# Listing the tokens of each expert by one-hot products and gathering their rows, in place of 48 scatters and a table in memory

### What does this kernel compute?

```python
def _moe2_ref(x, w_gate, w_noise, noise, w1, w2):        # x: 3072 x 512, 8 experts, hidden width 1024
    logits = x @ w_gate
    noisy_logits = logits + np.log1p(np.exp(x @ w_noise)) * noise
    top2 = np.argpartition(-noisy_logits, 2, axis=1)[:, :2]
    top2_l = np.take_along_axis(noisy_logits, top2, axis=1)
    top2_w = np.exp(top2_l - top2_l.max(-1, keepdims=True))
    top2_w /= top2_w.sum(-1, keepdims=True) + 1e-09
    out = np.zeros((N, D), dtype=np.float32)
    for e in range(E):
        for k in range(2):
            mask = top2[:, k] == e
            h = np.maximum(x[mask] @ w1[e], 0.0)
            out[mask] += top2_w[mask, k, None] * (h @ w2[e])
    return out.astype(np.float32)
```

### Which lines change?

The broadcast write of the table, the 48 scatters and the two reads are gone. The entries are stored in their natural order by one transfer (slot_rows, with 128 spare rows behind them). To find which entry belongs in each place, VectorE makes 16-bit one-hots of each entry's column and tile, ScalarE and VectorE make a product of the tile's one-hot with the partition's number and with the entry's number, and TensorE sums them over 48 matmuls in two pairs of groups around first_layer(6). VectorE turns the sums to row numbers, and GpSimd gathers 128 rows by an indirect DMA for each tile: eight tiles before the loop, and then tile i+8 behind the add of tile i. G's halves are scaled before the first expert's second-layer weights instead of after them, Gs has another layout with longer runs, and its 16 transfers are issued by SyncE and ScalarE, eight each. The last first-layer weights (expert 7) load behind the first second-layer weights instead of ahead of them. Semaphore declarations and a few moved waits are left out here.

```diff
@@ -45,7 +45,7 @@
     mv_h = mem_v.rearrange("b h m d -> (b h) m d")
-    table = nc.dram_tensor("slot_table", [TILES * P, ROW], F32, kind="Internal").ap()
+    slot_rows = nc.dram_tensor("slot_rows", [2 * N + P, ROW], F32, kind="Internal").ap()
@@ -71,6 +71,9 @@
         stat = sb("stat", [P, 64])
+        iota16 = sb("iota16", [P, P], F16)
+        entry16 = sb("entry16", [P, NT * 2, 2], F16)
+        pid = sb("pid", [P, 2])
         ps = ctx.enter_context(nc.psum_tensor("ps", [P, 8, 512], F32))
@@ -154,7 +157,22 @@
         sclG = stat[:, E:2 * E]
-        posi = zeros[:, 0:2 * NT].bitcast(I32).rearrange("p (k t) -> p k t", k=2)
+        ENT = 2 * NT
+        LP = 4
+        PER = ENT // LP
+        IDS = 56
+        posi = zeros[:, 0:ENT].bitcast(I32)
+        slot_row = zeros[:, 184:184 + IDS].bitcast(I32)
+        posf = small[:, 448:448 + ENT]
+        tile_i, col_i = [small[:, 496 + ENT * i:496 + ENT * (i + 1)].bitcast(I32) for i in range(2)]
+        tile16, col16 = [small[:, ENT * i:ENT * (i + 1)].bitcast(F16).rearrange("p (j s) -> p j s", s=2)
+                         for i in range(2)]
+        empty = small[:, 96:96 + IDS]
+        row_f = small[:, 160:160 + IDS]
+        in_col = at(0, 0, ENT * P // 2).bitcast(F16).rearrange("p (j c) -> p j c", c=P)
+        in_tile = at(2, 0, ENT * IDS // 2).bitcast(F16).rearrange("p (j i) -> p j i", i=IDS)
+        marks = at(2, ENT * IDS // 2, ENT * IDS).bitcast(F16).rearrange("p (j a i) -> p j a i", a=2, i=IDS)
         te, real = [zeros[:, 64 + 56 * i:120 + 56 * i].bitcast(I32) for i in range(2)]
@@ -170,7 +188,7 @@
-        Gs = at(10, 0, SLOT).bitcast(F16).rearrange("p (e n) -> p e n", e=E)
+        Gs = at(10, 0, SLOT).bitcast(F16).rearrange("p (j e n) -> p j e n", j=4, e=E)
@@ -414,7 +438,7 @@
                 load_a(n)
-            for e in range(E):
+            def load_b(e):
                 if e < 7:
@@ -424,30 +448,29 @@
                 e = sp.value_load(perm[0:1, k:k + 1], min_val=0, max_val=E - 1)
-                sp.dma_start(at(k + 1 if k < E - 1 else 9, 0, SLOT).rearrange("p (c n) -> p c n", c=FT),
+                sp.dma_start(at(k + 1, 0, SLOT).rearrange("p (c n) -> p c n", c=FT),
                              w2b[bass.ds(e, 1)].rearrange("o (c p) n -> p (o c) n", p=P)
...
+            for e in range(E - 1):
+                load_b(e)
             sp.wait_ge(perm_ready, 1)
-            for k in range(2):
-                used_a(9 + k)
-                load_w2(k)
+            used_a(9)
+            load_w2(0)
+            load_b(E - 1)
+            sp.wait_ge(listed, 1)
+            used_a(10)
+            load_w2(1)
             sp.wait_ge(w2_loaded[0], 16)
...
             sp.wait_ge(ghi_ready, E)
-            sp.wait_ge(glo_ready, E)
-            for r in range(4):
+            for r in (0, 2):
                 for j in range(4):
-                    sp.dma_start(Gs[r * Q:(r + 1) * Q, :, j * FQ:(j + 1) * FQ],
-                                 G16[j * Q:(j + 1) * Q, r % 2, :, :]).then_inc(gs_loaded, 16)
+                    sp.dma_start(Gs[r * Q:(r + 1) * Q, j].rearrange("p e n -> p (e n)"),
+                                 G16[j * Q:(j + 1) * Q, 0].rearrange("p e n -> p (e n)")).then_inc(gs_loaded, 16)
             sp.wait_ge(w2_loaded[1], 16)
             sp.sem_inc(w2_raw, 1)
-            sp.wait_ge(rows_scattered, 16 * 2 * NT)
-            for i, n, loaded in ((0, 4, table_loaded), (4, TILES - 4, table_rest)):
-                sp.dma_start(tab[:, i:i + n], table[i * P:(i + n) * P].rearrange("(i p) c -> p i c", p=P)
-                             ).then_inc(loaded, 16)
@@ -543,8 +566,18 @@
             pool.wait_ge(const_ready, 2)
-            pool.dma_start(table.rearrange("(i p) c -> p i c", p=P),
-                           trow[:, :].unsqueeze(1).to_broadcast([P, TILES, ROW])).then_inc(table_cleared, 16)
+            pool.dma_start(slot_rows[2 * N:2 * N + P], trow[:, :]).then_inc(spare_stored, 16)
+            pool.wait_ge(memv_spread, PAIRS)
+            nc.gpsimd.iota(iota16[:, :], [[1, P]], base=0, channel_multiplier=0,
+                           allow_small_or_imprecise_dtypes=True).then_inc(list_const, 1)
+            pool.wait_ge(list_const, 1)
+            nc.gpsimd.iota(entry16[:, :, :], [[1, ENT], [0, 2]], base=0, channel_multiplier=0,
+                           allow_small_or_imprecise_dtypes=True).then_inc(list_const, 1)
+            for n, base in enumerate((1, 2 * N + ENT)):
+                pool.wait_ge(list_const, n + 2)
+                nc.gpsimd.iota(pid[:, n:n + 1], [[0, 1]], base=base, channel_multiplier=1,
+                               allow_small_or_imprecise_dtypes=True).then_inc(list_const, 1)
@@ -556,14 +589,18 @@
-            pool.wait_ge(table_cleared, 16)
             pool.wait_ge(const_ready, 9)
-            for kk in range(2):
-                pool.wait_ge(rows_ready, kk + 1)
-                for t in range(NT):
-                    pool.indirect_dma_start(
-                        out=table, out_offset=bass.IndirectOffsetOnAxis(ap=posi[:, kk, t:t + 1], axis=0),
-                        in_=crow[:, t, kk, :], in_offset=None).then_inc(rows_scattered, 16)
+            pool.wait_ge(gates_placed, 1)
+            pool.dma_start(slot_rows[0:2 * N].rearrange("(p r) c -> p (r c)", p=P),
+                           crow.rearrange("p t k c -> p (t k c)")).then_inc(rows_stored, 16)
+            def gather(i):
+                if i:
+                    pool.wait_ge(gathered, i * 16)
+                pool.indirect_dma_start(
+                    out=tab[:, i, :], out_offset=None, in_=slot_rows,
+                    in_offset=bass.IndirectOffsetOnAxis(ap=slot_row[:, i:i + 1], axis=0)).then_inc(gathered, 16)
@@ -574,11 +611,17 @@
+            AHEAD = 8
+            pool.wait_ge(spare_stored, 16)
+            pool.wait_ge(rows_stored, 16)
+            pool.wait_ge(slot_row_ready, 1)
+            for i in range(AHEAD):
+                gather(i)
             pool.wait_ge(out_zeroed, 32)
-            pool.wait_ge(table_loaded, 16)
-            pool.wait_ge(table_rest, 16)
             for i in range(TILES):
                 add(i)
+                if i + AHEAD < TILES:
+                    gather(i + AHEAD)
             pool.wait_ge(added, 16 * TILES)
@@ -835,8 +878,26 @@
             mm(ps[:, 6, E:2 * E], allone[:, :], rt, start=True, stop=True).then_inc(ranks_done, 1)
-            for e in range(2, E):
+            def listing(n):
+                if n == 0:
+                    pe.wait_ge(entry_marked, 1)
+                    pe.wait_ge(part_marked, 1)
+                pe.wait_ge(in_col_ready, n + 1)
+                for j in range(n * PER, (n + 1) * PER):
+                    last = mm(ps[:, 2, 0:2 * IDS], in_col[:, j, :], marks[:, j].rearrange("p a i -> p (a i)"),
+                              start=(j == 0), stop=(j == ENT - 1))
+                if n == LP - 1:
+                    last.then_inc(listed, 1)
+            for e in range(2, 6):
                 first_layer(e)
+            listing(0)
+            listing(1)
+            first_layer(6)
+            listing(2)
+            listing(3)
+            first_layer(7)
@@ -853,7 +914,7 @@
                     last = mm(psH[par][:, c // 4, (c % 4) * P:(c % 4 + 1) * P],
-                              Gs[:, bass.ds(expert, 1), c * P:(c + 1) * P].rearrange("p o n -> p (o n)"),
+                              Gs[:, c // 2, bass.ds(expert, 1), c % 2 * P:(c % 2 + 1) * P].rearrange("p o n -> p (o n)"),
                               csT[par], start=True, stop=True)
@@ -1015,15 +1076,24 @@
-            for e in range(E):
+            def keep_g(e):
                 act.wait_ge(g_done, e + 1)
...
+            for e in range(3):
+                keep_g(e)
+            act.wait_ge(in_tile_ready, 1)
+            act.wait_ge(list_const, 4)
+            nc.scalar.activation(marks[:, :, 0], in_tile, ACT.Copy, scale=pid[:, 0:1]).then_inc(part_marked, 1)
+            for e in range(3, E):
+                keep_g(e)
...
                     act.wait_ge(c_spread, i - 1)
+                act.wait_ge(gathered, (i + 1) * 16)
                 nc.scalar.copy(cst[par].rearrange("p (a b s) -> p a b s", a=2, b=2),
@@ -1056,8 +1126,13 @@
                 last.then_inc(ghi_ready, 1)
-            act.wait_ge(table_loaded, 16)
+            act.wait_ge(glo_ready, E)
+            for r in (1, 3):
+                for j in range(4):
+                    act.dma_start(Gs[r * Q:(r + 1) * Q, j].rearrange("p e n -> p (e n)"),
+                                  G16[j * Q:(j + 1) * Q, 1].rearrange("p e n -> p (e n)")).then_inc(gs_loaded, 16)
+            act.wait_ge(te_ready, 1)
             place(0, 0, early=True)
@@ -1325,14 +1400,33 @@
             V.tensor_copy(crow[:, :, 0, NS], pair[:, 3, :])
-            V.tensor_tensor(crow[:, :, 1, NS], pair[:, 2, :], pair[:, 3, :], ALU.mult)
-            dve.wait_ge(out_zeroed, 32)
```

(63 more changed lines are left out.)

### Where does the old version spend its time?

How to read it: one execution, slowest core, us unless ns; L and a number is a source line. 1 busy time by engine, 2 the same in 40 slices (tenths; PEclk the granted TensorE clock), 3 DMA queues, 4 the chain that set the end, 5 groups by cost and what they waited for, 6 DMA issues and landing times.

```text
span 686.9 us, 15631 instructions
## 1 busy us (share of the span) xinstructions
PE 546.7 (80%) x5188; PEld 329.9 (48%) x5189; DVE 340.2 (50%) x575; ACT 255.8 (37%) x553; POOL 233.9 (34%) x191
## 2 busy tenths in 40 slices
PE   4788888885968866640049999999999999999992
PEld 3677777774725543310025544454545454544440
DVE  4466565663672216618216666666666666422220
ACT  2666566772311002100114444344444444444430
POOL 2465554445000000478713323332323232322221
PEclk9899898886989989775559999999999999999997
DMA  5699988732999999990544545455555553333332
GB/s 142 216 231 235 263 236 244 199 92 88 310 124 399 398 397 406 409 379 19 133 62 93 112 103 110 104 108 106 107 107 107 107 107 46 46 46 46 46 47 31
DMA packets 103142, 112.67 MB, mean 164 GB/s; under 512 B 40160, under 2 KB 69648, under 8 KB 103104
## 3 DMA queue, kind: packets, MB, share of 16 engines
q1 hardware_dynamic: 91664, 89.28, 41.2%
q0 software_dynamic: 11440, 22.87, 21.3%
HBM read 87.27 MB, written 22.76 MB: 160 GB/s over the span
## 4 chain that ended last, share of the span: by engine, by line
PE 71%; POOL 8%; issue 7%; DVE 4%; DMA 4%; ACT 3%; SPq 0%; ACTq 0%; POOLq 0%; DVEq 0%
PE ps L864 42%; POOL slot_table L564 7%; PE ps L624 4%; PE ps L855 4%; PE ps L620 4%; PE ps L608 3%; PE ps L651 3%; DMA arena<-in_moe_w_dram 3%; PE ps L688 2%; PE ps L794 2%; PE ps L765 2%; PE ps L637 1%; PE ps L734 1%; PE ps L699 1%; ACT arena L953 1%
## 5 line engine op out<-in xcount | busy, mean ns | idle before, releaser
L864 PE MATMUL ps<-arena 128*128 x1320 | 299.8, 381 | 4.0 <-issue 3.3
L864 PEld LDWEIGHTS ps<-arena 128*128 128x128 f16 x1320 | 125.9, 98 | 143.1 <-issue 10.5
L1435 DVE SCALAR_TENSOR_TENSOR arena<-ps,arena 128x1024 f16<-128x1024 f32 x55 | 67.3, 1224 | 166.0 <-ACT arena L1041 166.0
L1041 ACT ACTIVATE arena<-ps 128x512 f16<-128x512 f32 x110 | 59.7, 595 | 137.0 <-PE ps L855 137.0
L573 POOL DMA_INDIRECT out_dram<-arena x27 | 48.8, 1807 | 107.8 <-ACT arena L1053 68.2
L564 POOL DMA_INDIRECT slot_table<-arena,zeros x48 | 50.7, 1057 | 29.8 <-DVE zeros L1333 15.5
L573 POOL DMA_INDIRECT out_dram<-logits,arena x14 | 26.2, 1870 | 70.6 <-ACT logits L1053 51.8
L1370 DVE TENSOR_REDUCE stat<-arena 128x1 f32<-128x2048 f32 x16 | 36.3, 2276 | 18.8 <-SPq L436 18.8
L620 PE MATMUL ps<-arena 128*128 128x16 f32 (+1 forms) x192 | 26.4, 277 | 22.3 <-issue 16.8
L573 POOL DMA_INDIRECT out_dram<-comb,arena x14 | 23.6, 1682 | 53.1 <-DMA out_dram<-logits,arena 28.4
L620 PEld LDWEIGHTS ps<-arena 128*128 128x128 f32 x192 | 25.1, 209 | 26.4 <-issue 26.4
(11 more groups left out here) (222 smaller groups left out, 732.8 us busy)
## 6 DMA issues: line engine op xcount, KB each, us to landing
arena<-in_moe_w_dram SPq DMA_DIRECT2D x20, 2048.0 KB, 22.2
arena<-in_moe_w_dram SPq DMA_DIRECT2D x12, 1024.0 KB, 5.5
arena<-in_moe_w_dram SPq DMA_DIRECT2D x24, 512.0 KB, 3.2
out_dram<-zeros POOLq DMA_DIRECT2D x2, 3200.0 KB, 19.4
arena<-in_q_dram SPq DMA_DIRECT2D x16, 384.0 KB, 3.6
arena<-in_k_dram SPq DMA_DIRECT2D x16, 384.0 KB, 4.3
arena<-in_v_dram SPq DMA_DIRECT2D x32, 176.0 KB
arena<-arena SPq DMA_DIRECT2D x16, 128.0 KB, 3.0
```

Source lines behind the costliest of these rows:

```text
L864: last = mm(psY[par], hT[par][:, ph, c, :], W2[:, bass.ds(expert, 1), pw, c, :].rearrange("p o n -> p (o n)"), start=(c == 0 and ph == 0 a ...
L1041: nc.scalar.activation(hT[par][:, 0, 4 * n:4 * n + 4, :].rearrange("p c n -> p (c n)"), psH[par][:, n, :], ACT.Relu).then_inc(relu_act, 1)
L1435: V.scalar_tensor_tensor(out=hT[i % 2][:, 1].rearrange("p c n -> p (c n)"), in0=psH[i % 2].rearrange("p a n -> p (a n)"), scalar=0.0, in1= ...
```

### What were the times without the change?

| what | value |
|---|---|
| time, median of 3 runs | 692.52 us |
| profiled execution, its own time | 688.65 us |
| its span, first to last instruction | 686.9 us |
| TensorE (PE) busy | 546.7 us, 80% |
| VectorE (DVE) busy | 340.2 us, 50% |
| ScalarE (ACT) busy | 255.8 us, 37% |
| GpSimd (POOL) busy | 233.9 us, 34% |
| 48 scatters, L564 | 50.7 us busy, mean 1057 ns, 29.8 us idle just before them |
| adds to the output, L573 (27 + 14 + 14) | mean 1807, 1870, 1682 ns |
| chain that ended last | PE 71%, POOL 8%, issue 7%, DVE 4%, DMA 4%, ACT 3% |
| PEclk, in 40 slices of 17.2 us | 9899898886989989775559999999999999999997 |
| DMA busy, the same slices | 5699988732999999990544545455555553333332 |

### What happened to the run time?

The kernel now needs 5.4% less time.

The kernel with the change takes 655.41 us (median of 4 runs, 650.72 to 657.09); the kernel before, timed beside it, 692.42 us (4 runs, 691.13 to 693.2). The ratio is 0.9456, 95% interval 0.9401 to 0.9511: 37 us or 5.4% faster.

The account below looks back on a forecast made before the run. TensorE is busy almost throughout the loop, so its start, set by VectorE's work once the scatters go, was taken to move: 692.5 - 21 (start) - 7 (table write) + 3 (gather contention) = 668 us, 8 in 10 between 656 and 679.

Parts of the forecast that it names:

- The loop's start: First product with second-layer weights: scatters and table read leave its path, so it moves from 354.30 to about 333, 21 us gained.
- VectorE's split of the first second-layer weights would end last: VectorE ahead of the loop: the split, 307.04 to 321.6 before, now follows G's halves and ends at about 333 us.
- the one-hots: VectorE's listing from 281.7 us: about 11,500 columns of work, at most 14 us, perhaps half that in 16 bits.
- The table's write: Weight stream up to 307 us: without the 136-byte-row write about 3 MB fewer left at 206 us, 7 us gained.
- The gathers in the loop: Loop over tiles: a gather's issue fits into an add's landing, but contention may cost 2 to 4 us; 3 us taken.
- Its strongest way to a slower kernel: Loop: gathers come on top of the adds, 1.3 us on each of 47 tiles, 61 us, about 725; slower 0.05.

### Why was the prediction right in its direction and 12.6 us too slow in its size?

**The main cause.** The change made the kernel 37 us faster (692.42 to 655.41 us), and nearly all of it lies ahead of the loop over tiles. It has two causes: the 48 scatters no longer hold up the loop's start (20.3 us, together with the new order of VectorE's work on G, the product of slot_out and the first-layer weights), and the broadcast write of the table in 136-byte rows no longer holds up the weights of the first mixture (11.9 us). Cut into stretches and averaged over the traces that share each form (three or four with scatters and table, six to ten with the list and the gathers), the start of the loop counted from the end of the first mixture came 20.3 us earlier (93.3 to 73.0), the first mixture, counted from the products that gather its tokens into slots on, got 11.9 us shorter (65.1 to 53.2), the loop 1.6 us shorter (333.1 to 331.5) and attention, which the change doesn't touch, ended 2.2 us earlier (169.3 to 167.1). These sum to 36.0 of the 37 us.

**The loop's start: right.** The prediction took 21 us for scatters, list and G together, and 20.3 were measured. It said that VectorE's split of the first second-layer weights would end last, and the trace shows the first product with those weights at 320.10 us, 0.14 us behind the end of the split. That the sum came out so near is in part luck, as errors inside it cancelled. From the start of the one-hots to the end of the table of tiles the prediction had 27 us (281.7 to 309), and the trace has 21.9 (268.72 to 290.6): the one-hots took 6.7 us, not up to 14, though VectorE then stood idle for 8.30 us until TensorE had summed the list. From there to the end of G's halves it had 10 us, and the trace has 13.8; for the split it had 14, and the trace has 15.5. The prediction left out that the change puts expert 7's first-layer weights behind other weights: they came only at 293.8 us, and VectorE waited 4.99 us for what TensorE made of them. With that load put back in its old place the loop starts 5 us earlier, and the kernel takes 652.57 us.

**The two parts need each other.** The list and the gathers alone took 668.32 us; the reordering of G with its new layout and second queue alone took 694.87 us, no gain at all; both took 655.41 us. Before the change the scatters ended last: their last one and the table's read landed at 350.2 us, and the loop began at 354.3. Once they are gone, G stands behind the split of other weights, and its new place is worth another 11 us. Of these the order gave 9 in the trace and 8 in the time (with only the old order put back the kernel took 663.23 us), and the second queue nothing that shows (656.56 us without it).

**The table's write: right in kind, too small in size.** The forecast failed in two terms of its sum, and this is the larger: 7 us were taken for it and 11.9 measured. The other is the price of the gathers in the loop, below: 3 us longer were taken, 1.6 us shorter measured. The prediction priced the write of 7,040 rows of 136 bytes at 7 us, from about 3 MB of weights held back in one trace. Its absence brought 11.9 us in the mean of the traces, and the same write put back into the new kernel cost 15 us in the trace and 15 to 16 us in time (671.48 us). The one trace that was read had the mildest of three executions: the stretch took 62.3 us there and 65.9 and 67.0 in the others, and between 200 and 206 us, where 219 GB/s had come back in it, the others still moved only 44 and 47. That the form of the write is the cause, and not its bytes, is shown: 917 KB written at the same place in runs of 1 KB cost about 1 us (656.83 us). Whether the shortness of the rows or their order in memory counts was not separated. Written earlier, inside attention, the small rows made attention 17 us longer, which is more than the 12 won later (696.03 us in all). The Trainium skill, DMA: Bandwidth & Descriptors, "Why small descriptors are slow", names a fixed overhead of about three cycles per packet and 32 bytes of metadata per descriptor. The runs agree in kind, but an estimate from the page's 32-byte beats (4.25 of data and 3 of overhead for 136 bytes) gives some 4 us for 957 KB at 400 GB/s, and the runs show 12 to 15.

**The gathers in the loop: no cost.** The prediction added 3 us for contention between the gathers and the adds. The loop took 331.5 us in the mean against 333.1 before, and with every gather made twice 329.3 us (656.27 us in all). Its strongest way to a slower kernel, gathers that come on top of the chain of adds and cost 61 us, is refuted by that run: add follows add at 5.73 us with two gathers between them. The cause of the 1.6 us less isn't shown.

**What stays open.** Attention ended 2.2 us earlier in the mean of ten traces with the new list than in three with the old table, with a spread from 163.0 to 170.0 us. The earliest end, 163.0 us, goes with a granted clock of 0.93 from 30 to 160 us, where the three traces with the old table have 0.86 to 0.88; the other nine end at 167.6 us in the mean. The traces don't tell whether a small part of this belongs to the change. Of the 12.6 us between forecast and measurement, the write makes 4.9, the gathers and the loop 4.6 (3 us longer expected, 1.6 us shorter measured), attention 2.2 and the loop's start -0.7, in all 11.0; the rest is not assigned.

### What carries over to other kernels?

When several paths meet at one point, price each of them up to that point before the longest is shortened: here the 93 us up to the loop fell by 9.3 with the list and the gathers alone, by nothing with the new order of G alone, and by 20.3 with both. A transfer of small rows inside a stage that is bound by weight loads can be dear even if nobody waits for it, as the 12 to 15 us here show: look for a full DMA share at a low rate, remove it or make its runs long, and don't expect that moving it to another busy stage helps. GpSimd work that fits between an indirect add's issue and its landing cost nothing here, and running it twice was a quick test of that. Take the price of a stage from more than one trace: the same code took 62.3 to 67.0 us in the stage that was priced from 62.3.

### What did the runs show of the hardware that was not expected?

- A write of 957 KB in rows of 136 bytes beside a weight stream kept the DMA engines at a share of 1.17 to 1.21 while 47 to 65 GB/s moved, and lengthened the stage by 12 to 15 us; 917 KB in runs of 1 KB left the rate at 381 GB/s.
- Loads of another queue were held up too: with the same write inside attention one load of q was waited for during 19.9 us, where the longest such wait without it was 6.4 us.
- ScalarE and SyncE, issuing eight transfers each at the same time, took 7.16 and 7.50 us, 0.9 us for one, where SyncE alone took 10.19 us for the same 16 transfers, 0.64 us for one. So with two queues the issues were over after 7.8 us instead of 10.2, and not after half.
- A one-hot of 2,688 columns in 16 bits, both operands broadcast with pairs kept adjacent, took 1.56 us on VectorE; ScalarE took 2.54 us for a scaling of the same size.
